# mLSTM and two gated feed-forward layers: running maximum read from DRAM for all partitions, and the causal mask as a select on GpSimd

### What is the reference?

```python
for t in range(S):                       # B=2, H=8, S=768, D=40
    m_new = np.maximum(f_gate[:, :, t] + m, i_gate[:, :, t])
    f_stab = np.exp(f_gate[:, :, t] + m - m_new)
    i_stab = np.exp(i_gate[:, :, t] - m_new)
    C = f_stab * C + i_stab * outer(v_t, k_t)
    n = f_stab * n + i_stab * k_t
    y[:, :, t] = sigmoid(o_gate_t) * (C @ q_t) / max(|n . q_t|, 1)
x = y as (1536, 320)
x = (sigmoid(x @ w_gate) * (x @ w_val)) @ w_out      # d_ff 1536
return ((x @ w_a) * (x @ w_b)) @ w_out2              # d_ff 1536
```

### Which lines change?

For chunks 4 to 11 the running maximum is stored to DRAM as one set of rows (before: two, high and low) and read back with a load that writes all 128 partitions of a new tile `levels`, which shares its place with `arow`. GpSimd sets the entries with `s > t` to 2^100 by a select, and ScalarE's exponential reads `levels` in SBUF. The spreading matmuls of these chunks, the split of their maxima (a copy on VectorE, a subtraction on GpSimd) and a memset of eight entries for each chunk are gone. Chunks 0 to 3 stay as they are. The waits that the spreading matmuls had from chunk 5 on go to the score matmuls.

```diff
@@ def chunk_set
+            rows = ExitStack()
+            row_tile = rows.enter_context(nc.sbuf_tensor(f"arow{s}", [P, HEADS * P], F32R))
+            rows.close()
+            return (ab("levels", [P, HEADS * P]), row_tile, ab("q_blk", [TRI, HEADS * P]), ab("k3_", [TRI, 3 * P]),
...
@@ sync: load_rows(n)
-                wait(sp, pe_ab, 2 * before(n) + 2)
+                if n > ALONE:
+                    sp.wait_ge(act_e, 2 * n)
+                else:
+                    wait(sp, pe_ab, 2 * before(n) + 2)
                 if n >= ALONE:
-                    sp.dma_start(arow[s][HI:LO + 1:LO - HI, :].bitcast(F32),
-                                 a_dram[:, n * HEADS * P:(n + 1) * HEADS * P]).then_inc(ld_a[s], 16)
+                    sp.dma_start(levels[s][:, :],
+                                 a_dram[n * HEADS * P:(n + 1) * HEADS * P].partition_broadcast(P)).then_inc(ld_a[s], 16)
                     return
...
-            sp.wait_ge(pool_lo, 1)
-            store_rows(a_hi[:, :].bitcast(F32), a_dram[0], 2, CHUNKS, st_rows)
-            store_rows(a_lo[:, :].bitcast(F32), a_dram[1], 2, CHUNKS, st_rows)
+            sp.wait_ge(dve_gate, 20)
+            store_rows(m_row, a_dram, 2, CHUNKS, st_rows)
             load_w(2)
             load_q(4)
-            sp.wait_ge(st_rows, 32)
+            sp.wait_ge(st_rows, 16)
             load_rows(4)
@@ tensor: spread(n), scores(n, half), values(n)
-                    elif n <= ALONE:
-                        pe.wait_ge(act_e, 2 * (0, 2, 3)[n - 2] + half + 1)
-                    elif half == 0:
-                        pe.wait_ge(dve_xlo, n)
                     else:
-                        wait(pe, dve_c, n if last_with_state(n - 1) else 0)
-                        wait(pe, dve_tr, n - 8)
+                        pe.wait_ge(act_e, (0, 4)[n - 2] + half + 1)
...
+                elif n > ALONE and half == 0:
+                    pe.wait_ge(dve_xlo, n)
                 elif n > ALONE:
-                    pe.wait_ge(act_e, 2 * n + half + 1)
+                    wait(pe, dve_c, n if last_with_state(n - 1) else 0)
+                    wait(pe, dve_tr, n - 8)
...
-                pe.wait_ge(dve_fix, n + 1)
+                if n < ALONE:
+                    pe.wait_ge(dve_fix, n + 1)
+                else:
+                    pe.wait_ge(dve_p, 2 * n + 2)
@@ tensor: order of work
             to_state(3)
-            spread(4)
             turn(2)
...
                 up(u, 0)
-                if k == 0:
-                    spread(n)
@@ scalar: weigh(n, half)
-                act.wait_ge(pe_ab, 2 * n + half + 1)
+                if n < ALONE:
+                    act.wait_ge(pe_ab, 2 * n + half + 1)
+                else:
+                    act.wait_ge(pool_mask, n - ALONE + 1)
                 for h in range(HEADS // 2):
...
+                    level = (spread_bank(n, half)[:, h * P:(h + 1) * P] if n < ALONE
+                             else levels[set_of(n)][:, at:at + P])
@@ vector
-                if half:
+                if half and n < ALONE:
                     dve.wait_ge(dve_p, 2 * n + 2)
                     dve.memset(pt[s][LO:LO + 1, LO - 1::P], 0.0).then_inc(dve_fix, 1)
...
-            dve.tensor_copy(a_hi[:, 2 * P:], m_row[:, 2 * P:]).then_inc(dve_split, 1)
@@ gpsimd
+            def mask(n):
+
+                level = levels[set_of(n)][:, :].rearrange("s (h t) -> s h t", t=P)
+                pool.wait_ge(ld_a[set_of(n)], 32 * BATCH + 16 * (n - ALONE + 1))
+                pool.affine_select(level, level, [[0, HEADS], [1, P]], ALU.is_gt, BIG, base=1,
+                                   channel_multiplier=-1).then_inc(pool_mask, 1)
...
-            pool.wait_ge(dve_split, 5)
-            pool.tensor_tensor(a_lo[:, 2 * P:], m_row[:, 2 * P:], a_hi[:, 2 * P:].bitcast(F32),
-                               ALU.subtract).then_inc(pool_lo, 1)
             open_x(1)
...
             open_x(3)
+            mask(4)
             w_low(0)
...
                     open_x(n)
+                    if n + 1 < NCH:
+                        mask(n + 1)
                 for f in W_AT.get(u, ()):
                     w_low(f)
```

More of the change, by code:

```diff
@@ L102, in ab @@
                 return stack.enter_context(nc.sbuf_tensor(f"{name}{s}", shape, dt))
-            return (ab("q_blk", [TRI, HEADS * P]), ab("k3_", [TRI, 3 * P]), ab("q3_", [TRI, 3 * P]),
-                    ab("i_rep", [TRI, 3 * P]), ab("arow", [P, HEADS * P], F32R), ab("vk_", [P, VALL + 3 * TRI]),
+            rows = ExitStack()
+            row_tile = rows.enter_context(nc.sbuf_tensor(f"arow{s}", [P, HEADS * P], F32R))
+            rows.close()
+            return (ab("levels", [P, HEADS * P]), row_tile, ab("q_blk", [TRI, HEADS * P]), ab("k3_", [TRI, 3 * P]),
+                    ab("q3_", [TRI, 3 * P]), ab("i_rep", [TRI, 3 * P]), ab("vk_", [P, VALL + 3 * TRI]),
                     ab("pt", [P, HEADS * P]), ab("x_raw", [P, DM]), ab("x_n", [P, 3 * P]),
@@ L132, in build @@
         set0 = chunk_set(ctx, 0)
-        q_blk, k3, q3, i_rep, arow, vk, pt, x_raw, x_n, den, rec = zip(set0, set1)
+        levels, arow, q_blk, k3, q3, i_rep, vk, pt, x_raw, x_n, den, rec = zip(set0, set1)
         w_hi, w_lo = sb("w_hi", [P, 6 * WC], F32R), sb("w_lo", [P, 6 * WC], F32R)
@@ L154, in build @@
         GB, VB, OB, XY = bank[0], bank[1], bank[2:6], bank[6:8]
-        a_dram = nc.dram_tensor("a_scratch", [2, CHUNKS * ROWS * P], F32, kind="Internal").ap()
+        a_dram = nc.dram_tensor("a_scratch", [CHUNKS * ROWS * P], F32, kind="Internal").ap()
         i_dram = nc.dram_tensor("i_scratch", [CHUNKS * ROWS * P], F32, kind="Internal").ap()
@@ L164, in build @@
         ld_w = [sem(f"ld_w{i}") for i in range(RING)]
-        (dve_gate, dve_split, dve_rows, dve_dec, dve_zero, pool_sel, tri_set0, tri_set1, pool_lo) = (
+        (dve_gate, dve_split, dve_rows, dve_dec, dve_zero, pool_sel, tri_set0, tri_set1, pool_mask) = (
             sem(n) for n in ("dve_gate", "dve_split", "dve_rows", "dve_dec", "dve_zero", "pool_sel", "tri_set0",
-                             "tri_set1", "pool_lo"))
+                             "tri_set1", "pool_mask"))
         (pe_cols, act_cols, act_irow, act_o, act_dec) = (
@@ L386, in spread @@
                 s = set_of(n)
-                pe.wait_ge(ld_a[s], 32 * (use_of(n) + 1) if n < ALONE else 16 * (n + 1))
+                pe.wait_ge(ld_a[s], 32 * (use_of(n) + 1))
                 for half in range(2):
@@ L609, in weigh @@
                 wait(act, dve_p, 2 * n - 1 + half)
-                act.wait_ge(pe_ab, 2 * n + half + 1)
+                if n < ALONE:
+                    act.wait_ge(pe_ab, 2 * n + half + 1)
+                else:
+                    act.wait_ge(pool_mask, n - ALONE + 1)
                 for h in range(HEADS // 2):
                     at = (half * HEADS // 2 + h) * P
+                    level = (spread_bank(n, half)[:, h * P:(h + 1) * P] if n < ALONE
+                             else levels[set_of(n)][:, at:at + P])
                     col = n * HEADS + half * HEADS // 2 + h
-                    a = act.activation(wt[:, at:at + P], spread_bank(n, half)[:, h * P:(h + 1) * P], ACT.Exp, scale=-1.0,
+                    a = act.activation(wt[:, at:at + P], level, ACT.Exp, scale=-1.0,
                                        bias=g_col[:, col:col + 1])
@@ L631, in w_high @@
                 if j == 6:
-                    act.wait_ge(st_rows, 32)
+                    act.wait_ge(st_rows, 16)
                     act.wait_ge(st_irow, 32)
```

### What does the profiler show before the change?

The page is one execution under the profiler, slowest core; times in us unless marked ns, Lnnn a source line. Parts: engine busy times, 40 slices in busy tenths (PEclk is TensorE's granted clock), DMA queues, the critical chain, the costliest instruction groups (busy, mean ns, idle before and its releaser), DMA issues.

```text
span 484.9 us, 6578 instructions
## 1 busy us (share of the span) xinstructions
PE 473.3 (98%) x2547; PEld 414.3 (85%) x2547; DVE 176.3 (36%) x348; ACT 181.3 (37%) x345; POOL 103.2 (21%) x90
## 2 busy tenths in 40 slices
PE   7978999999999999999999999999999999999997
PEld 5867788888898988988888888888888888888886
DVE  6855433333354433344322234222222222222223
ACT  4546565462626262423443444222232222222222
POOL 3368746542020201000354444000000000000000
PEclk9998999999999999999999999999999999999999
DMA  5674725312130316000123310000010000100001
GB/s 140 222 215 149 238 75 166 104 44 59 45 101 10 92 31 209 2 0 1 47 93 97 118 62 1 0 1 0 1 55 1 0 1 0 56 0 1 0 1 54
DMA packets 19850, 30.24 MB, mean 62 GB/s; under 512 B 2276, under 2 KB 15036, under 8 KB 19820
## 3 DMA queue, kind: packets, MB, share of 16 engines
q1 hardware_dynamic: 19191, 28.83, 19.0%
q10 hardware_dynamic: 629, 1.00, 0.6%
HBM read 27.72 MB, written 2.07 MB: 61 GB/s over the span
## 4 chain that ended last, share of the span: by engine, by line
PE 91%; POOL 3%; DMA 3%; issue 1%; SPq 1%; DVE 0%; POOLq 0%; DVEq 0%
PE bank L512 53%; PE bank L529 26%; PE bank L440 4%; PE bank L418 3%; POOL w_lo L994 2%; DMA vk<-vk_in 2%; PE bank L434 1%; PE bank L398 1%; PE bank L453 1%; DMA i_row<-i_in 1%; PE bank L494 1%; PE bank L480 1%; PE bank L464 1%; POOL x_n L973 0%; PE bank L473 0%
## 5 line engine op out<-in xcount | busy, mean ns | idle before, releaser
L840 DVE TENSOR_TENSOR h_ff<-bank,s_ff 128x512 f32<-128x512 f32 x72 | 49.8, 692 | 196.9 <-PE bank L512 194.0
L512 PE MATMUL bank<-xt,w_hi 128*128 128x512 f32 x360 | 118.6, 394 | 1.4 <-issue 1.4
L671 ACT CAST h_hi<-h_ff 128x512 fp32r<-128x512 f32 x72 | 44.7, 620 | 139.3 <-DVE h_ff L840 136.3
L664 ACT ACTIVATE s_ff<-bank 128x512 f32<-128x512 f32 x72 | 43.2, 599 | 135.3 <-PE bank L512 135.2
L512 PE MATMUL bank<-xt,w_lo 128*128 128x512 f32 x216 | 84.7, 392 | 0.0
L512 PEld LDWEIGHTS bank<-xt,w_hi 128*128 128x128 f32 x360 | 65.6, 188 | 13.3 <-issue 1.6
L846 DVE TENSOR_TENSOR h_lo<-h_ff,h_hi 128x512 fp32r<-128x512 f32 x72 | 51.5, 716 | 50.5 <-ACT h_hi L671 50.5
L512 PE MATMUL bank<-xt,w_hi_mid 128*128 128x512 f32 x180 | 59.3, 394 | 0.0
L512 PE MATMUL bank<-xt,w_hi_end 128*128 128x512 f32 x180 | 59.2, 394 | 0.0
L512 PEld LDWEIGHTS bank<-xt,w_lo 128*128 128x128 f32 x216 | 40.5, 188 | 8.8
L529 PE MATMUL bank<-w_hi,h_hi 128*128 128x320 f32 x144 | 45.2, 314 | 0.0
(11 more groups left out here) (106 smaller groups left out, 651.3 us busy)
## 6 DMA issues: line engine op xcount, KB each, us to landing
w_raw<-w_in SPq DMA_DIRECT2D x24, 544.0 KB, 4.3
vk<-vk_in SPq DMA_DIRECT2D x12, 344.0 KB, 3.2
k<-kq_in SPq DMA_DIRECT2D x11, 180.0 KB
y<-rows_t SPq DMA_DIRECT2D x12, 160.0 KB, 1.9
q<-kq_in SPq DMA_DIRECT2D x10, 180.0 KB
q_blk<-q_in SPq DMA_DIRECT2D x22, 60.0 KB
osig_b<-o_in SPq DMA_DIRECT2D x8, 160.0 KB, 3.4
i_rep<-i_scratch SPq DMA_DIRECT2D x20, 60.0 KB
```

The source lines that it names most:

```text
L512: mm = pe.matmul(up_bank(u, gv)[:, :], w_part(low, f, (gv * 3 + kt) * P, P), xt[:, xb * TOK + g * TG:xb * TOK + (g + 1) * TG], start=(j == ...
L664: act.activation(s_ff[u % 2][:, :], up_bank(u, 0)[:, :], ACT.Sigmoid if u < UNITS // 2 else ACT.Copy).then_inc(act_s, 1)
L671: act.copy(h_hi[u % 2][:, :], h_ff[u % 2][:, :]).then_inc(act_h, 1)
L840: dve.tensor_tensor(h_ff[u % 2][:, :], up_bank(u, 1)[:, :], s_ff[u % 2][:, :], ALU.mult).then_inc(dve_h, 1)
```

### What were the times without the change?

| | |
|---|---|
| three runs, median (range) | 488.56 us (487.08 to 490.21) |
| the profiled execution, its own time | 486.62 us |
| its span | 484.9 us |
| granted TensorE clock, mean | 0.993 |
| busy, TensorE matmul / weight load | 473.3 us (98%) / 414.3 us (85%) |
| busy, VectorE / ScalarE / GpSimd | 176.3 (36%) / 181.3 (37%) / 103.2 us (21%) |
| chain that ended last | TensorE 91%, GpSimd 3%, DMA 3% |
| moved by DMA | 30.24 MB, mean 62 GB/s |
| weight tile of 544 KB, issue to landing, median | 4.3 us |
| `vk` of 344 KB, issue to landing, median | 3.2 us |

### Faster or slower?

The edit hardly moved the run time (-0.43%).

The changed kernel takes 486.07 us (median of 20 runs, 485.34 to 490.28); the kernel before took 488.51 us beside it (median of 20 runs). One of those 20 took 950.36 us, the others 485.54 to 491.30; the ratio leaves that one out. It is 0.9957, with a 95% interval of 0.9939 to 0.9974: 2.1 us faster (1.3 to 3.0 us), within 1%. The profiled execution took 485.53 us, its span 483.7 us. In each kernel profiled here, the time of the profiled run is 1.7 to 1.9 us above its span. That run lies 0.5 us under the median of its kernel, the profiled run of the kernel before (486.62 us) 1.9 us under the median of its own.

The account below looks back on a forecast made before the run. TensorE was taken to bound the steady part. Seven pairs gone (-3.4 us), chunk 4's select (+0.6) and a late load (+0.2) summed to -2.6 us, so 486.0 us, within 1% (chance 0.84); range 484.0 to 488.0.

Parts of the forecast that it names:

- Seven pairs at 0.48 us, 3.4 us: Steady part, TensorE: seven pairs of spreading matmuls between feed-forward matmuls leave the chain of waits, 7 x 0.48 = 3.4 us gained.
- Chunk 4's pair is worth nothing, since GpSimd holds the start: Before the feed-forward: removing chunk 4's spreading matmuls frees up to 0.5 us of TensorE, swallowed by its wait for GpSimd.
- A select of 1.1 to 1.3 us: GpSimd, chunks 4 to 11: each added select over 128x1024 was estimated at 1.1 to 1.3 us.
- The selects from chunk 5 on cost nothing: GpSimd, from chunk 5 on: the added selects fall where it idles for microseconds, at no cost.
- The removed subtraction on GpSimd and the removed copy on VectorE give nothing: GpSimd and VectorE: both removed instructions lie before waits on other loads, so no gain.
- Price of the start, 0.6 us for the select and 0.2 us for a late load: Start, chunk 4: select 1.2 less 0.65 us idle gives 0.6 us lost; 512 KB load, about 4.3 us, 0.2 us for lateness.
- The strongest way to the other side: Start: select does not hold GpSimd up, VectorE finishes chunks 2 and 3 sooner; 1.5 us earlier, about 483.5 us; chance 0.10.

### Why the prediction came out right, and which of its terms were off

The kernel was predicted at 486.0 us and took 486.07 us; its ratio to the kernel before is 0.9957 (0.9939 to 0.9974), and 0.9969 (0.9950 to 0.9988) in a second series. The main cause is the one that the prediction named: TensorE has no gap in the steady part, and seven pairs of spreading matmuls went out of it. The part of the span behind the turn of chunk 4's output shows it, because it hardly varies: 428.9 to 429.0 us in three profiled kernels that spread chunks 5 to 11 on TensorE, and 425.3 to 425.4 us in nine that don't. (The two with matmuls of zeros took 425.6 and 426.0 us.) Part of this gain is given back at the start, where GpSimd's new select and the wait for its load delay chunk 4's output, for which TensorE waits before it can go on.

**Seven pairs at 0.48 us, 3.4 us: right, a little small.** The gain behind the turn of chunk 4's output is 3.65 us. A pair stood in the chain of waits with 0.48 us; the unit with a pair took 4.17 us and takes 3.66 us without one, so that a pair also cost 0.03 us around it. That makes 3.6 us for seven.

**Chunk 4's pair is worth nothing, since GpSimd holds the start: right.** With the changed kernel TensorE waited 1.40 us for chunk 4's output, and with matmuls of zeros that quickened TensorE's work ahead of it, the wait was 1.73 us.

**A select of 1.1 to 1.3 us, estimated from a copy of the same shape (1,037 ns): right.** It took 1,094 ns.

**The selects from chunk 5 on cost nothing: right.** With each of the seven done twice, 8.1 us more of GpSimd, the kernel took 486.46 us (ratio 0.9945) and 425.3 us behind the turn of chunk 4's output, as without.

**The removed subtraction on GpSimd and the removed copy on VectorE give nothing: borne out, but not run alone.** The subtraction took 1.26 us at 26.68 us in the kernel before. In the first profile of the changed kernel GpSimd's waits behind that place are longer instead: 0.93 us for a load that it had not waited for, and 2.52 instead of 1.28 us ahead of chunk 2's decay.

**Price of the start, 0.6 us for the select and 0.2 us for a late load: the mechanism was right, the size too small.** The measured gain of 2.1 us against 3.65 us behind the turn of chunk 4's output leaves 1.5 us for the start (2.1 us by the second series), where 0.8 us was predicted. Two steps were off. First, the load of 512 KB was priced at 4.3 us, the median of a weight tile's load over the whole kernel. At this place the DMA engines have no time left (their busy share was 0.99 from 36 to 40 us in the first profile of the changed kernel, at 256 GB/s, where the whole span averages 71), and the load took 6.94 us in the second one. Nor is it its size alone: the 8 KB load of the old way, issued at 34.58 us in the kernel before with its first subtraction moved, held TensorE up until 39.78 us. In nine profiled kernels with chunk 4's select (the changed one twice, and seven edits of it or of the kernel before) the select waited for its load in three, 0.98, 1.23 and 2.75 us: those where chunk 3's output was there earliest, at 38.7 to 38.9 us. In the other six that output came at 39.2 to 42.0 us and the load was there. Its landing is a floor under the start, and takes back what an early start would give.

Secondly, the sum let 0.65 us that GpSimd idled before its fifth low-part subtraction absorb part of the select. That gap is no store of slack: the subtraction waits for ScalarE's high part, which waits for a load that is issued only when GpSimd has freed a ring slot by its second subtraction. So the gap can move along with a delay; it was still 0.64 us in the first profile of the changed kernel, 0.36 us in the second, and 0.14 us or less in four others. Even there little came back: the stretch from the second subtraction's start to the fifth's end took 10.41 to 10.45 us in those five, where it had taken 10.65 us, because in the four the fifth subtraction itself took 2.8 to 3.0 us instead of 2.53 us.

That 486.0 and 486.07 us nearly coincide is luck. By the ratio the change is worth 2.1 us where 2.6 us were forecast. Two errors partly cancelled, 0.25 us too little gained in the steady part and 0.7 us too little lost at the start, and the 0.5 us that remain are within the interval of the measurement.

**The strongest way to the other side (the start comes 1.5 us earlier, too): did not happen.** It needed a select that does not hold GpSimd up. VectorE's stretched addition did shrink, from 2.20 to 0.79 us, but the first feed-forward matmul came at 46.25 us in one profile of the changed kernel and at 45.35 us in the other, against 44.29 us before; in the second it had waited 3.32 us for GpSimd's first subtraction.

**What did chunk 4's new way cost in all?** With only chunk 4 changed the kernel was 2.5 us slower than before (1.3 to 3.8 us), its select 1.09 us and a wait of 0.98 us for the load. With chunk 4 alone left as before it was 4.2 us faster than before (2.8 to 5.6 us). Both agree with a price of some 2 us for chunk 4, of which 1.1 us is the select. That the wait for the load is in the rest is seen in three profiles; how much of the rest it is on average was not measured. The nearest is the kernel that keeps the load and leaves out the select: its ratio of 0.9951 is 0.9 us better than that of the changed kernel beside it, and 1.8 us worse than with chunk 4 as before, both with overlapping intervals. The granted TensorE clock may have a share, too. Its mean was 0.987 over 12 executions of the changed kernel and 0.988 over the 23 of the kernel before beside them; with only chunk 4 changed it was 0.984 over 12, and 0.988 over the 26 beside those. Among the executions of the kernel before, a mean lower by 0.01 went with about 2 us more. So I estimate the clock's share at 0.2 to 0.8 us; whether the lower clock costs this time or only comes with TensorE's longer waits was not separated. How much of the variation of 1 to 2 us between starts comes from loads before the change acts (the load of chunk 3's values was issued between 28.01 and 31.96 us in the profiles) stays open.

**The better version.** With the first subtraction ahead of chunk 2's decay, the third high part ahead of chunk 2's turn, and ten matmuls of zeros in TensorE's wait, the kernel took 483.62 us, ratio 0.9897 (0.9861 to 0.9933), over 6 executions: against the changed kernel a rough 3 us of the start that had nothing to do with the spreading matmuls.

### What carries over to other kernels?

Price what is taken out of a saturated engine by the step of the unit with and without it, and find the last point where that engine waits for another: what is added to the other engine ahead of that point costs up to its full time, less only what a later wait of that engine takes up anyway; behind it seven times as much was free. Read the landing time of a new load from loads of that stretch and not from a median over the kernel. Before an idle gap is counted as slack, ask whether its end moves with the work that is to fill it.

### What did the runs show of the hardware?

In the first profile of the changed kernel the granted TensorE clock fell to its lower level (0.50, 1.2 GHz) for the stretch from 36 to 44 us, after TensorE had waited 3.55 us with no matmul; the 16 value matmuls of chunk 3 took 3.40 us and the 8 score matmuls of chunk 4 took 3.62 us. In its second profile TensorE had waited 1.05 us at that place, the clock was at its upper level (1.00, 2.4 GHz) from 32 to 44 us, and the same matmuls took 1.95 and 2.00 us. With ten matmuls of zeros in that wait the clock was 1.00 from 36 to 40 us and they took 1.87 and 1.90 us. With the same ten and two more edits it had fallen again within that stretch (0.69), behind a wait of 1.06 us, and the scores took 3.39 us. The Trainium skill, page "TensorE: Matmul & The Clock Gate", section "What's actually happening", puts it so that "the default state is throttled, and activity releases the throttle"; the first two profiles agree, with the numbers above. With the matmuls of zeros alone the total time moved by less than its interval, since GpSimd was what the start waited for.

A VectorE addition of 120x328 with both operands in SBUF took 2.20 us before, while GpSimd subtracted with two inputs (VectorE's timeline of the kernel before):

```profile
39.39 2.20 DVE L828 TENSOR_TENSOR cst<-cst,t_st 120x328 f32<-120x328 f32 x1
```

In the changed kernel the same addition began beside the select, which has one input, and took 0.79 us:

```profile
40.82 0.79 DVE L836 TENSOR_TENSOR cst<-cst,t_st 120x328 f32<-120x328 f32 x1
```

The Trainium skill, page "GPSIMD Engine Reference", section "Key points", says that GpSimd shares its SBUF interfaces with VectorE, with contention for VectorE's instructions with two SBUF inputs. The trace agrees (2.20 us), and a comparison of all profiles says more: it is not the select's single input that makes the difference, but how soon the GpSimd instruction ends. At 90 of the 93 places in the fourteen profiles where it began beside a GpSimd instruction, it ended 0.34 to 0.36 us after that instruction's end, whichever that was: the subtraction (it ended at 41.24 us, the addition at 41.60 us in the kernel before), the select (41.26 and 41.61 us), or the multiplication with two inputs that writes chunk 3's output (38.92 and 39.27 us in the second profile of the changed kernel). Without chunk 4's select it stood beside the subtraction again and took 2.23 us. Where GpSimd was idle, in the kernel with only chunk 4 changed, it took 0.50 us. The other three places ended later, by 0.42, 0.44 and 2.16 us.
